# Transfers of 512 KB in a window of three, and expert weights halved and spread over the attention steps

### What does this kernel compute?

```python
q, k, v = (split each head's 576 rows into 9 chunks of 64)        # 8 batches, 8 heads, head size 64
attn = softmax(q @ k.T / 8)                                       # inside a chunk of 64
x = (attn @ v) -> (4608 tokens, 512)
logits = x @ phi                                                  # 32 slots, 4 for each of 8 experts
slot_in = softmax(logits over tokens).T @ x
slot_out[e] = relu(slot_in[e] @ w1[e]) @ w2[e]                    # w1: 512x1024, w2: 1024x512
y = softmax(logits over slots) @ slot_out
out = max(y @ a1, y @ a2, y @ a3) @ w_out                         # 512x768 each, 768x512
```

### What was edited?

A transfer waits until the transfer three places before it has landed. `v[i]` is begun at the end of step i of SyncE's loop, and no longer ahead of `q[i + 2]`; `v[0]` and `v[1]` too are begun inside the loop. The 16 ring units are moved in 32 halves of 512 KB, two in each of the steps 2 to 17. As PARTS is 1, q, k and v stay whole; q and k have semaphores of their own.

```diff
--- before.py
+++ after.py
@@ -33,6 +33,9 @@
 QUANTA = TILES // 2
 QW = 4 * 4 * CHUNK
 UNIT = 2048
+PARTS = 1
+PIECE = QW // PARTS
+IN_FLIGHT = 3
 RING = 16
 WARM = 12
 AHEAD = 3
@@ -193,9 +196,8 @@
         c16 = sem("c16")
         warm_zero = sem("warm_zero")
         phi_in = sem("phi_in")
-        qk_in = [sem(f"qk_in{i}") for i in range(2)]
-        v_in = [sem(f"v_in{i}") for i in range(2)]
-        prefetched = sem("prefetched")
+        q_in, k_in, v_in = ([[sem(f"{n}_in{i}{r}") for r in range(PARTS)] for i in range(2)] for n in "qkv")
+        prefetched = [sem(f"prefetched{r}") for r in range(UNIT // PIECE)]
         unit_in = {n: sem(f"unit_in{n}") for n in range(RING, 4 * EXPERTS)}
         w_in = [sem(f"w_in{n}") for n in range(2 * FB)]
         wout_a_in = sem("wout_a_in")
@@ -305,35 +307,54 @@
             sp.dma_start(phi_sb[:, :, :], phi.rearrange("(b p) s -> p b s", p=P)).then_inc(phi_in, 16)
 
 
-            def load_qk(i):
+            flight = []
+
+            def transfer(to, what, landed, count):
+
+                if len(flight) >= IN_FLIGHT:
+                    sp.wait_ge(*flight[-IN_FLIGHT])
+                sp.dma_start(to, what).then_inc(landed, 16)
+                flight.append((landed, count))
+
+            def load(i, at, what, landed):
+                for r in range(PARTS):
+                    piece = slice(PIECE * r, PIECE * r + PIECE)
+                    transfer(arena[:, QW * at:QW * at + QW][:, piece], what[i][:, piece], landed[i % 2][r],
+                             16 * (i // 2 + 1))
+
+            def load_q(i):
                 wait(sp, s_done, i - 1)
-                sp.dma_start(q_sb[i % 2].rearrange("p c g t -> p (c g t)"), qT[i]).then_inc(qk_in[i % 2], 16)
-                sp.dma_start(k_sb[i % 2].rearrange("p c g t -> p (c g t)"), kT[i]).then_inc(qk_in[i % 2], 16)
+                load(i, 2 * (i % 2), qT, q_in)
+
+            def load_k(i):
+                wait(sp, s_done, i - 1)
+                load(i, 2 * (i % 2) + 1, kT, k_in)
 
             def load_v(i):
                 wait(sp, x_done, i - 1)
-                sp.dma_start(v_sb[i % 2].rearrange("p c g t -> p (c g t)"), v[i]).then_inc(v_in[i % 2], 16)
-
-            fetched = itertools.count()
-
-            def prefetch(count):
-                for n in itertools.islice(fetched, count):
-                    sp.dma_start(ring[:, n * UNIT:(n + 1) * UNIT], experts[n]).then_inc(prefetched, 16)
-
-            load_qk(0)
-            load_qk(1)
-            load_v(0)
-            load_v(1)
+                load(i, 4 + i % 2, v, v_in)
+
+            pieces = itertools.product(range(RING), range(UNIT // PIECE))
+
+            def prefetch(quarters):
+                for n, r in itertools.islice(pieces, quarters * UNIT // PIECE // 4):
+                    piece = slice(PIECE * r, PIECE * r + PIECE)
+                    transfer(ring[:, UNIT * n:UNIT * n + UNIT][:, piece], experts[n][:, piece], prefetched[r],
+                             16 * (n + 1))
+
+            for i in range(2):
+                load_q(i)
+                load_k(i)
 
 
             for i in range(QUANTA):
-                if i > 1:
-                    load_v(i)
+                early = 2 if i > 1 else 0
+                prefetch(early)
                 if i + 2 < QUANTA:
-                    load_qk(i + 2)
-                    prefetch(i % 2)
-                else:
-                    prefetch(4)
+                    load_q(i + 2)
+                    load_k(i + 2)
+                prefetch(early)
+                load_v(i)
 
             last_reads = [(s_done, QUANTA - 1), (s_done, QUANTA), (x_done, QUANTA)]
             for n in range(RING, EARLY):
@@ -378,9 +399,11 @@
         def _(pe):
             def scores(i, u, g):
 
-                pe.wait_ge(qk_in[u], 32 * (g + 1))
                 wait(pe, shifted, i)
                 for c in range(4):
+                    if c * PARTS % 4 == 0:
+                        pe.wait_ge(q_in[u][c * PARTS // 4], 16 * (g + 1))
+                        pe.wait_ge(k_in[u][c * PARTS // 4], 16 * (g + 1))
                     for pair in range(4):
                         at = 256 * (c // 2) + CHUNK * pair
                         for e in range(2):
@@ -401,10 +424,11 @@
 
             def values(i, u, g):
 
-                pe.wait_ge(v_in[u], 16 * (g + 1))
                 pe.wait_ge(pT_sb, i + 1)
                 wait(pe, xT_in_sb, i)
                 for c in range(4):
+                    if c * PARTS % 4 == 0:
+                        pe.wait_ge(v_in[u][c * PARTS // 4], 16 * (g + 1))
                     for pair in range(4):
                         at = 256 * (c // 2) + CHUNK * pair
                         for e in range(2):
@@ -519,7 +543,8 @@
             def arrived(e, i):
 
                 if e < 4:
-                    pe.wait_ge(prefetched, 16 * RING)
+                    for r in range(UNIT // PIECE):
+                        pe.wait_ge(prefetched[r], 16 * (4 * e + i + 1))
                 else:
                     pe.wait_ge(unit_in[4 * e + i], 16)
```

### Where does the old version spend its time?

The page is one execution under the profiler, slowest core; times in us unless marked ns, Lnnn a source line. Parts: engine busy times, 40 slices in busy tenths (PEclk is TensorE's granted clock), DMA queues, the critical chain, the costliest instruction groups (busy, mean ns, idle before and its releaser), DMA issues.

```text
span 399.2 us, 10380 instructions
## 1 busy us (share of the span) xinstructions
PE 362.4 (91%) x4324; PEld 205.5 (51%) x4324; DVE 225.5 (56%) x405; ACT 170.2 (43%) x266; POOL 71.0 (18%) x80
## 2 busy tenths in 40 slices
PE   5795997997988979995996999999999999999997
PEld 2784787886866644441332334444444444444444
DVE  2696698896985862654497545444444444444410
ACT  1363363453543520114446345544444554455521
POOL 2000000000000000000001334433333333333310
PEclk9899898998996999997899899999999999999999
DMA  7987787896997999999930010211111111111122
GB/s 295 332 312 284 270 281 298 297 315 238 335 343 291 421 418 386 376 422 420 401 150 1 2 53 28 80 55 53 53 55 53 53 53 53 53 53 53 53 79 79
DMA packets 20808, 78.25 MB, mean 196 GB/s; under 512 B 2720, under 2 KB 2976, under 8 KB 16672
## 3 DMA queue, kind: packets, MB, share of 16 engines
q1 hardware_dynamic: 20768, 77.67, 51.1%
HBM read 68.22 MB, written 9.44 MB: 195 GB/s over the span
## 4 chain that ended last, share of the span: by engine, by line
PE 77%; DMA 8%; DVE 5%; issue 5%; ACT 3%; POOL 1%; SPq 0%; DVEq 0%; ACTq 0%
PE bank L629 32%; PE pair_s L388 7%; PE pair_x L412 6%; PE pair_x L421 5%; DMA ring<-experts 5%; PE pair_t L399 4%; DMA arena<-kT 3%; PE bank L429 3%; PE pair_s L612 3%; PE pair_t L612 3%; PE pair_x L612 2%; DVE w_max L896 2%; PE bank L445 2%; PE pair_x L535 2%; PE pair_x L563 2%
## 5 line engine op out<-in xcount | busy, mean ns | idle before, releaser
L629 PE MATMUL bank<-ring 128*128 128x512 f16 x630 | 145.8, 381 | 3.9 <-POOL ring L1152 3.8
L629 PEld LDWEIGHTS bank<-ring 128*128 128x128 f16 x630 | 61.4, 98 | 80.3 <-issue 7.3
L1152 POOL TENSOR_TENSOR ring<-ring 128x512 f16<-128x512 f32 x54 | 62.4, 1157 | 109.6 <-ACT ring L1065 109.6
L1065 ACT CAST ring<-ring 128x512 f16<-128x512 f32 x54 | 33.3, 618 | 55.2 <-DVE ring L932 55.2
L924 DVE SCALAR_TENSOR_TENSOR ring<-pair_s,ring 128x512 f32<-128x512 f32 x27 | 18.7, 691 | 42.7 <-ACT ring L1059 42.7
L924 DVE SCALAR_TENSOR_TENSOR ring<-pair_x,ring 128x512 f32<-128x512 f32 x27 | 18.7, 692 | 40.6 <-ACT ring L1059 40.4
L412 PE MATMUL pair_x<-arena 64*64 64x64 f32 x1152 | 29.6, 227 | 8.2 <-issue 7.2
L388 PE MATMUL pair_s<-arena 64*64 64x64 f32 x1152 | 30.7, 235 | 5.2 <-DVE arena L718 2.8
L388 PEld LDWEIGHTS pair_s<-arena 64*64 64x64 f32 x1152 | 28.2, 143 | 6.8 <-issue 4.7
L412 PEld LDWEIGHTS pair_x<-arena 64*64 64x64 f32 x1152 | 26.7, 137 | 5.7 <-issue 5.7
L1136 POOL PARTITION_ALL_REDUCE newmax<-gmax x9 | 3.9, 437 | 140.3 <-DVE gmax L734 140.3
(11 more groups left out here) (135 smaller groups left out, 439.6 us busy)
## 6 DMA issues: line engine op xcount, KB each, us to landing
ring<-experts SPq DMA_DIRECT2D x29, 1024.0 KB, 9.9
arena<-qT SPq DMA_DIRECT2D x18, 512.0 KB, 5.5
arena<-kT SPq DMA_DIRECT2D x18, 512.0 KB, 6.2
arena<-v SPq DMA_DIRECT2D x18, 512.0 KB, 4.9
out<-ring SPq DMA_DIRECT2D x35, 256.0 KB, 2.0
arena<-w SPq DMA_DIRECT2D x12, 384.0 KB, 17.9
arena<-experts SPq DMA_DIRECT2D x3, 1024.0 KB, 16.7
work<-wout SPq DMA_DIRECT2D x1, 1024.0 KB, 14.5
```

Of the source, the lines that this page charges most:

```text
L629: mm = pe.matmul(bank[6 + m % 2][:, :], left, right, start=(r == 0), stop=(r == 3 * FB - 1))
L1065: act.copy(h_hi[par][:, f, :], h32[f % 2]).then_inc(hi_done, 1)
L1152: pool.tensor_tensor(h_lo[par][:, f, :], h32[f % 2], h_hi[par][:, f, :], ALU.subtract)\
```

### How long did it take before?

| what | value |
|---|---|
| time, median of 3 | 397.67 us (397.45 to 399.56) |
| the profiled execution's own time, and its span | 401.02 us, 399.2 us |
| TensorE busy over the span | 362.4 us (91%) |
| TensorE idle before 210 us with releaser "issue" | 7.2 us (L412) + 2.3 (L429) + 1.9 (L421) + 1.3 (L437) |
| from issue to landing, median: q, k, v; a ring unit | 5.5, 6.2, 4.9 us; 9.9 us |
| instruction fetches (q8) over the span | 31 packets, 0.51 MB |

### Did it help?

The edit cost 4.6% of the run time.

The changed kernel takes 417.43 us (median of 4 runs, 413.25 to 419.27) where the kernel before takes 398.62 us in the same runs. The ratio is 1.0455 with a 95% interval of 1.0365 to 1.0545, so it is slower by about 18 us. Some executions of a kernel fall into a slower state, over 1.5% above its fastest one: every ratio here leaves these out, while the medians and times have them in. The profiled execution took 416.92 us, with a span of 415.1 us.

The account below looks back on a forecast made before the run. TensorE's own work plus its pauses was taken to set the attention's end. Steps were to save 9 us and the start about 1 us, passing through nearly whole, giving 388 us, between 378 and 398.

Parts of the forecast that it names:

- A step of the attention takes 6.8 us, with 7.4 before: Attention, steps 2 to 17: a step moving 2.62 MB takes 6.8 us, so 15 x 0.6 = 9 us less.
- The prediction's way to a slower kernel: Attention: DMA gives only about 330 GB/s, a step takes 7.9 us, TensorE waits for q and k; near 404 us, chance 0.12.
- The 1 us that the start was to gain: Start of the kernel: about 1 us gained, since less is queued ahead of q[2] and k[2].
- The change fills the gaps of the DMA: Attention: queues shortened to 1.5 MB and expert weights filling DMA gaps, with 2.62 MB moved in a step.
- The 8 MB burst at the end of the attention disappears: End of the attention: the 8 MB burst of loads there goes away; no time of its own was given.
- The pauses of TensorE come from deep queues of loads: Attention: TensorE's 12.7 us of "issue" pauses inferred to be late instructions behind deep load queues; some would stay.
- The gain passes through to the end: Experts behind the attention: they wait for weights, a 19.78 us transfer, so the gain should pass through nearly whole.

### Why was the prediction wrong?

**What made the kernel slower.** Two costs, each shown alone. The first is the window of three transfers, which holds the loads near 300 GB/s: with the window taken away and the order, the halves and the spread of the change kept, the kernel took 405.9 us in place of 417.4, and the rate from 20 to 120 us rose from 303 to 340 GB/s. The second is the spread, the moving of expert units out of the last two steps of the attention into all of the steps 2 to 17: alone, without window and halves, it took 407.3 us (ratio 1.025) against some 398 before. The window put alone into the kernel before took 410.0 us (ratio 1.032). The two do not simply multiply (1.025 x 1.032 is 1.058, together they measured 1.0455). A reason would be that the window alone lost its time in the burst of units behind step 15, and that with the spread there is no such burst; this is read from the traces and was not tried.

**A step of the attention takes 6.8 us, with 7.4 before.** This is the step that failed. The prediction had the DMA's rate at a full queue (422 GB/s) and on the mean of the attention (300 GB/s), and 6.8 us ask for some 385 GB/s under the window. For that, three transfers of 0.524 MB must land in 4.1 us; the loads of the kernel before took 4.9 to 6.2 us, and three in 5.5 us are 286 GB/s. The prediction did not set the one against the other. Landing got quicker with less queued, but only to 5.1 us on the mean. Measured were 303 GB/s and 8.4 us a step, so 15 steps took 15 us more and not 9 us less. The prediction's way to a slower kernel was of this kind (330 GB/s, waits of TensorE in every step, near 404 us), but it gave a slower kernel only 0.12, and the waits were for v (19.7 us) and k (4.7 us), not for q. Nor would the 6.8 us have held with a wider window: with six transfers open a step took 7.9 us, and with the spread alone 8.0 us. The 1 us that the start was to gain was not there either: scores of step 2 began at 16.25 us, with 16.20 before.

**The change fills the gaps of the DMA.** It did: some transfer is always open, and from 20 to 120 us the busy share of the DMA engines rose from 0.82 to 0.89. But the rate rose only from 297 to 303 GB/s, as the packets took longer: those of 4 KB took 190 ns on the mean, with 182 before and 175 where the window was taken away, and those of 8 KB, which took 338 ns before, were replaced by pairs of 4 KB. As the attention now carries 14 and not 8 units by the start of the last two steps, it lasts longer at nearly the same rate.

**The 8 MB burst at the end of the attention disappears.** It was booked as no loss, yet the burst was cheap where it stood: from 131 to 151 us it ran at 420 GB/s while TensorE finished the attention without a wait for a load. After the change the DMA ran at 161 GB/s from 171 to 181 us, because the next units must wait for ring places that the experts free. Bytes were moved out of a stretch where the DMA ran full at no cost into one where, with the spread alone, the pauses of TensorE rose from 12.7 to 18.1 us.

**The pauses of TensorE come from deep queues of loads.** This stays open. In the changed kernel the pauses did fall, from 12.7 to 3.3 us, but that was no gain, since TensorE stood for 24.4 us waiting for v and k instead. With the window alone put into the kernel before, 9.9 us were left of 12.7. They were 9.1 us with no units in the first 16 steps, 18.1 us with a unit in each of the steps 2 to 17, and 19.8 us with the change but no window. So they grow with the load; but whether the bytes of a step or the bytes that are open set them, these kernels do not tell apart. With the same bytes in a step the deeper queue had the longer pauses (12.7 against 9.9 us, 19.8 against 3.3), as the prediction would have it, but a TensorE that waits more for loads may also give its instructions more time. That the pauses are late instructions fits the times: each of the five in the kernel before ends 2.27 to 2.50 us after an instruction packet of 16 KB begins. No run took the fetches away.

The Trainium skill, Runtime: NRT & Kernel Launch, section "Instruction fetch mechanics", says that the sequencer fetches instructions in blocks of 16 KiB over its own DMA queue and that crossing a block is mostly hidden. The trace agrees with the 16 KB. If the pauses are these fetches, it does not agree with "mostly hidden" for this stage: 12.7 us of pauses before the change.

**The gain passes through to the end.** The passing through was right, with the other sign: scores of step 17 came 15.2 us later, the experts' longest transfer began 20.8 us later, and the profiled execution took 15.9 us longer, against one of before that was itself above its median.

### What carries over to other kernels?

A window on open transfers bounds the rate: bytes in the window over the time to landing. Before choosing one, work out the landing time that the wanted rate asks for and hold it against the landing times of the profile before. Those are an estimate only, as landing gets slower with more open: here medians of 4.5 to 5.5 us with three transfers of 512 KB open, which gave 303 GB/s, and of 5.7 to 7.6 us with up to six, which gave 341 GB/s, as much as no window.

Loads that run in a burst are not bad for that. Ask what the DMA does in the stretch from which they are taken and in the one to which they go: here the burst ran at 420 GB/s and TensorE waited for none of it, and where the units went the pauses of TensorE grew.

A wait that the profile puts down to "issue" can be a wait for a load: three of them ended 0.09 us behind the landing of k. Compare their ends with the landings before reading them as one kind.

### What did the runs show of the hardware?

Packets of the same 4 KB took a median of 159 ns in every kernel, but with the window of three 9.2% of them, between 20 and 120 us, took over 240 ns, and with no window 4.7%. The mean was 190 ns with it and 175 ns without it. Where the queue is often short for another reason, with the units left to the last two steps, 9.0% took over 240 ns. So the greater part of the rate lost to the window lies in the packets and not in idle engines, whose busy share fell only from 0.92 to 0.89. Why they are slower was not settled.

Size made little difference here: whole units of 1 MB gave 335 GB/s from 20 to 120 us (the spread alone), halves of 512 KB without a window 340 GB/s. The Trainium skill, DMA: Bandwidth & Descriptors, section "Rules for kernel authors", asks for 1 MiB or more in a DMA for the best rate. These two runs show no loss at half of that with enough transfers open, though neither kept the engines wholly busy (0.88 and 0.92).

The time from the begin of an instruction packet to the end of TensorE's pause was nearly the same in all kernels with such pauses, 2.2 to 2.6 us for most, whatever else the DMA engines carried.
